# The width of the token groups in a feed-forward part: 424 columns in place of 472

### Which function is being tuned?

```python
# block 1: softmax-weighted sum over 7 earlier tokens, per head
x_unf = x_pad[:, idx, :].reshape(B, S, K, H, group)
x = np.einsum('hk,bskhg->bshg', w, x_unf).reshape(B, S, D)
# block 2
theta = x @ w_theta
y = einsum('ts,bsd->btd', w_tok_r, x*cos(theta)) + einsum('ts,bsd->btd', w_tok_i, x*sin(theta))
u = x + y
x = u + np.maximum(u @ w_ch, 0.0)
# block 3, whose second half is the feed-forward part
h = x.transpose(0, 2, 1) @ U @ V
u = x + h.transpose(0, 2, 1)
out = u + np.maximum(u @ w_ch1, 0.0) @ w_ch2
```

### Which lines change?

`FW`, the width of a token group, goes from 472 to 424. `FG`, the number of groups, follows: ten in place of nine, with 408 columns in the last in place of 448. Every tile of the feed-forward part that has `FW` in its shape (`half`, `v_raw`, `v_s`, `moved`, `hid_h`, `hid_l`, `res`, `full_h`, `full_l`) gets narrower, a filler that keeps two of them at their address grows, and `v3` and `out` in DRAM are laid out in ten groups. There are 20 units in place of 18. Nothing else changes.

```diff
 FT = FF // P
-FW = 472
+FW = 424
 FG = -(-SEQ // FW)
```

### What does the profiler show before the change?

How to read it: one execution, slowest core, us unless ns; L and a number is a source line. 1 busy time by engine, 2 the same in 40 slices (tenths; PEclk the granted TensorE clock), 3 DMA queues, 4 the chain that set the end, 5 groups by cost and what they waited for, 6 DMA issues and landing times.

```text
span 2698.0 us, 35271 instructions
## 1 busy us (share of the span) xinstructions
PE 2691.9 (100%) x14117; PEld 2494.4 (92%) x14117; DVE 2160.8 (80%) x2481; ACT 1082.1 (40%) x1493; POOL 218.4 (8%) x272
## 2 busy tenths in 40 slices
PE   9999999999999999999999999999999999999999
PEld 7999999999999999999999999999999998888888
DVE  7988988899799799888888997997766885665655
ACT  6544433433433333343333334334232663343333
POOL 0111001001011011010010010110110210000000
PEclk9999999999999999999999999999999999999999
DMA  6879678678687687696696686776873210000000
GB/s 219 205 186 229 166 209 197 167 206 195 175 206 188 179 204 178 183 221 162 190 209 166 200 200 175 204 176 176 208 184 109 59 36 25 25 36 34 29 36 32
DMA packets 106642, 417.12 MB, mean 155 GB/s; under 512 B 11408, under 2 KB 33648, under 8 KB 106480
## 3 DMA queue, kind: packets, MB, share of 16 engines
q0 software_dynamic: 35200, 155.73, 32.3%
q1 hardware_dynamic: 71280, 259.14, 27.2%
HBM read 371.57 MB, written 38.93 MB: 152 GB/s over the span
## 4 chain that ended last, share of the span: by engine, by line
PE 99%; DVE 1%; ACT 0%; issue 0%; DMA 0%; DVEq 0%
PE bank L1431 24%; PE bank L1436 24%; PE bank L1432 24%; PE bank L1545 2%; PE bank L1549 2%; PE bank L1547 2%; PE bank L1546 2%; PE bank L1548 2%; PE bank L1568 2%; PE bank L1567 2%; PE bank L1569 2%; PE bank L1574 2%; PE bank L1573 2%; PE bank L1466 1%; PE bank L1376 1%; PE bank L1372 1%
## 5 line engine op out<-in xcount | busy, mean ns | idle before, releaser
L1431 PE MATMUL bank<-w_h,z_op 128*128 128x448 f32 (+1 forms) x3465 | 1227.8, 354 | 0.7 <-ACT z_op L720 0.6
L1432 PE MATMUL bank<-w_l,z_op 128*128 128x448 f32 (+1 forms) x3465 | 1226.4, 354 | 0.0
L1436 PE MATMUL bank<-w_h,z_op 128*128 128x448 f32 (+1 forms) x3465 | 1199.6, 354 | 0.0
L666 ACT ACTIVATE w_h<-w_raw 128x1344 fp32r<-128x1344 f32 (+1 forms) x385 | 486.0, 1262 | 1011.4 <-PE bank L1436 864.7
L1431 PEld LDWEIGHTS bank<-w_h,z_op 128*128 128x128 f32 x3465 | 651.0, 188 | 42.1 <-issue 1.2
L1436 PEld LDWEIGHTS bank<-w_h,z_op 128*128 128x128 f32 x3465 | 650.7, 188 | 41.6
L1432 PEld LDWEIGHTS bank<-w_l,z_op 128*128 128x128 f32 x3465 | 651.0, 188 | 40.7
L1067 DVE TENSOR_TENSOR w_l<-w_raw,w_h 128x1344 fp32r<-128x1344 f32 (+1 forms) x385 | 567.0, 1473 | 62.3 <-ACT w_h L666 61.8
L627 POOL DMA_DIRECT2D w_raw<-in_w_tok x220 | 193.3, 903 | 1843.3 <-DVE w_l L1067 1107.3
L1294 DVE SCALAR_TENSOR_TENSOR hid_l<-bank,hid_h 128x472 fp32r<-128x472 f32 (+1 forms) x216 | 139.8, 647 | 185.5 <-ACT hid_h L920 183.4
L920 ACT ACTIVATE hid_h<-bank 128x472 fp32r<-128x472 f32 (+1 forms) x216 | 121.7, 563 | 278.3 <-PE bank L1549 277.9
(11 more groups left out here) (168 smaller groups left out, 2916.4 us busy)
## 6 DMA issues: line engine op xcount, KB each, us to landing
w_raw<-in_w_tok SPq DMA_DIRECT2D x220, 672.0 KB, 4.7
w_raw<-in_w_tok POOLq DMA_DIRECT2D x220, 672.0 KB, 6.7
z_raw<-z_out SPq DMA_DIRECT2D x85, 576.0 KB, 6.7
z_out<-zf SPq DMA_DIRECT2D x65, 384.0 KB, 5.9
x_win<-in_xin SPq DMA_DIRECT2D x21, 585.0 KB, 7.2
out<-res SPq DMA_DIRECT2D x16, 708.0 KB, 3.1
ends<-u_l POOLq DMA_DIRECT2D x44, 96.0 KB, 2.2
v_raw<-in_v SPq DMA_DIRECT2D x9, 177.0 KB, 3.7
```

What stands on the lines that cost most here:

```text
L666: nc.scalar.activation(w_h[:, s % WRING, :, 0:n], w_raw[:, SLOT[s], :, 0:n], ACT.Copy).then_inc(wh_ready, 1)
L1431: mm(to, zh, w_h[:, slot, k, 0:n], start=(k == 0 and not goes_on), stop=False, skip_group_check=goes_on)
L1432: mm(to, zh, w_l[:, slot, k, 0:n], start=False, stop=False, skip_group_check=goes_on)
L1436: return mm(to, zl, w_h[:, slot, k, 0:n], start=False, stop=(k == KC - 1), skip_group_check=goes_on)
```

### How fast was the old version?

| | before |
|---|---|
| time, median of 3 (range) | 2700.82 us (2700.58 to 2701.03) |
| profiled execution, span | 2698.0 us |
| PE busy | 2691.9 us, 100%, 14117 matmuls |
| PE weight load busy | 2494.4 us, 92% |
| DVE busy | 2160.8 us, 80%, 2481 instructions |
| ACT busy | 1082.1 us, 40%, 1493 instructions |
| chain that ended last | PE 99%, DVE 1% |

### Faster or slower?

Change in run time: +0.14%.

The changed kernel takes 2704.25 us (median of 21 runs) and the kernel before 2700.36 us (21 runs, same chips): a ratio of 1.0014, 95% interval 1.0008 to 1.0020. It is 3.9 us slower, within the 0.2% that the prediction called no change, and 0.05 us above the top of its range.

What follows compares the result with a forecast made beforehand. TensorE was taken to bound the feed-forward part: 246 more matmuls at 5 ns add 1.2 us, the end and three low-rank matmuls save about 0.1 us each. Net 1 us slower: 2701.9 us, 8 in 10 between 2700.4 and 2704.2.

Steps and rivals of the forecast that it cites:

- no change within 0.2%: Whole kernel: 1 us slower, inside the bound of no change; chance 0.91, against 0.07 for slower and 0.02 for faster.
- TensorE bounds the part, and the other engines keep up: Feed-forward part: matmuls run back to back, 214 ns apart at 472 columns; the only wait on other engines, hid_l, totals 0.6 us.
- The way to 2709 us: Unit ends: fixed parts of VectorE and ScalarE no longer fit, each of 20 units begins 0.35 us late, giving about 2709 us.
- The narrower low-rank products: Steps ahead of the feed-forward part: the first pair's three low-rank matmuls save about 0.1 us.
- The end behind the last matmul: Kernel end: one addition and the store, at 408 columns in place of 448, save about 0.1 us.
- The weight loads set no floor: Matmul starts: 128x128 weight loads don't limit the distance, since the same loads go by every 147 ns at 320 columns.
- The fixed part, 5 ns a matmul and 1.2 us in all: Feed-forward part: each matmul costs about 5 ns beyond its columns, so 246 more matmuls add 1.2 us.
- by these numbers 424 columns take 193 ns, so the part goes from about 470.5 to 471.8 us: Feed-forward part: start distance taken as 0.44 ns a column plus about 5 ns fixed, from starts at 320 and 472 columns.

### Why was the prediction right on the verdict and short on the size?

The change made the kernel 3.9 us slower (2704.25 us against 2700.36 us; 3.4 us in a second session). The prediction said about 1 us slower, a range of 2700.4 to 2704.2 us, and no change within 0.2%. The verdict and the direction held. The main cause of the slowdown is that matmuls cost more, not that anything waits: the feed-forward part, back to back on TensorE in both kernels, went from 472.03 to 474.95 us, and less than half of that is the fixed part of the 246 new matmuls. The rest, and what the 22 steps ahead of the part lost, goes with the width and with the places of the tiles in SBUF, which the sum didn't have.

**TensorE bounds the part, and the other engines keep up: right.** With ten groups the waits for `hid_l` were 0.9 us in all (0.6 and 0.3), against 0.8 us before (0.6 and 0.2; the prediction read only the first of the two rows). The way to 2709 us that it named, each of the 20 units beginning 0.35 us late, didn't come about: there was no new wait at a unit's end. The narrower low-rank products were forecast to save 0.1 us in the steps; with tiles left in place the steps went from 118.68 to 118.54 us. The end behind the last matmul was forecast 0.1 us shorter and went from 3.63 to 3.58 us, counted from that matmul's start to the trace's last.

**The weight loads set no floor: right.** Starts at 424 columns lie 193.7 ns apart, and with 384 columns 175.2 ns apart.

**The fixed part, 5 ns a matmul and 1.2 us in all: right, as a term.** Between 384 and 472 columns, in tiles of one size, the distance goes from 175.21 to 214.25 ns, a line of 0.444 ns a column and 4.9 ns fixed. Eleven groups of 384, with 492 matmuls more, cost 2.6 us in the part, 5.3 ns each. That the forecast hit 5 ns is partly luck. The two distances it worked from, 147 ns at 320 columns and 214 at 472, give 6.0 ns (1.5 us for the 246), and the eight distances that it read as 147 are 146.25 ns, which gives 3.7 ns (0.9 us). Measured from 432 columns in the same tiles (196.71 ns) in place of 384, the line to 472 columns has 7.3 ns fixed.

**The step that failed: "by these numbers 424 columns take 193 ns, so the part goes from about 470.5 to 471.8 us".** The sum took the distance for a straight line in the columns and for a thing that doesn't depend on where operands lie. Neither is so, and each is worth as much as the term forecast. (Both its figures for the part were too low, 470.5 against 472.03 us and 471.8 against 474.95; 1.5 us of that cancels in the difference.)

- At 424 columns, in a kernel that keeps every tile's old size and place, the distance was 193.47 ns, 0.5 ns above that line; over 2214 matmuls that is 1.15 us. With the 1.2 us of the fixed part it makes up the 2.40 us by which the part grew there (472.03 to 474.43 us).
- Narrower tiles move everything that lies behind them. In the changed kernel's own tiles the distance is 193.66 ns, and the part 0.5 us longer again (474.95 us).
- The same shift reaches the 22 steps ahead, which the prediction took as fixed but for three matmuls. They went from 118.54 us with the old places to 119.33 us, 0.8 us: 0.57 us in the products of `u_h` and `u_l`, 0.16 in those of `ends` and 0.12 in those of `vt_h` and `vt_l`; the others gave 0.05 us back.

The sum: 2.4 + 0.5 + 0.8 us, less 0.15 us by which the steps fell at the old places (0.06 us of it in the three narrower low-rank products) and 0.05 us at the end, is 3.5 us, between the two measured differences of the medians, 3.9 and 3.4 us. The profile shows 1.0 us more ahead of the steps; 0.8 us of it was one wait at 506 us that took only 0.2 us in a second profile of the same kernel, so its length belongs to the execution.

That the places of the tiles matter is shown, not argued. The same ten groups of 424 columns in tiles of 432 took 472.34 us for the part and 0.3 us over the kernel before as a whole. The kernel before in tiles of 480 took 469.83 us for the part, in place of 472.03. And TensorE alone, with no other engine at work, takes 186.7 to 193.4 ns for the same 424 columns by where the moving operand begins, with nothing to wait for.

The Trainium skill, "TensorE: Matmul & The Clock Gate", section "Back-to-back issue gap", gives an isolated distance of the columns over 2.4 GHz and 2.5 ns at full clock; an estimate by it is 199.2 ns at 472 columns and 215.8 at 512. For a stream of weight loads and matmuls the same section has about 131 ns at 512 columns. The traces differ from both: 214.25 ns at 472 columns in this kernel, and 226.9 ns at 512 columns for float32r operands with TensorE alone, at full clock. An estimate by the 2.5 ns of that page of the Trainium skill would put the 246 matmuls at 0.6 us.

**What stays open.** The mechanism behind the places isn't known. In the kernel the distance also differs between products that read one tile (in the kernel before, 211.5 to 215.1 ns for three kinds of products of one quarter of `hid_h`), and what sets that, the weights, the bank or the matmul just before, wasn't separated. No run varied the place of the weights. With TensorE alone the patterns repeat every two, three, four, five or eight matmuls, with four weight tiles and two banks throughout, so their length tells nothing. The 0.5 ns by which 424 columns lie above the line at old places is a mean over many places, and likely no property of the number 424: with TensorE alone, the mean of eight places at 424 columns (191.6 ns) lies 0.6 ns below the line through 384 and 472. Whether the 256 byte period holds in the kernel wasn't tested.

### What carries over to other kernels?

When matmuls run back to back, a change of a tile's size is also a change of the places of all tiles behind it; keep the addresses (by unused columns) when one wants to know what the size itself does, and look at the start distances of parts that were not touched. A forecast of a distance from two other widths was off by 0.5 to 0.8 ns here (and by up to 5.8 ns with TensorE alone); take it as about 1 ns, which on 2000 matmuls is 2 us: as much as small regroupings bring, so the range must hold it. Where TensorE bounds the time, a few tile strides and shifts are cheap to try once the grouping stands; here 64 unused bytes and 8 unused columns in each tile were worth 2.5 us (0 to 4.9 by the interval), more than any regrouping tried.

### What did the runs show of the hardware that was not expected?

- With TensorE alone, the start distance of float32r matmuls depends on where the moving operand begins, nearly with a period of 256 bytes: 173.3 to 176.9 ns at 384 columns, 186.7 to 193.4 at 424, 193.3 to 200.0 at 432, and 213.0 to 213.5 at 472 but for 210.9 at 64 bytes. The period isn't strict: at 424 columns 64 bytes have 193.2 ns and 320 bytes 186.7. In the kernel's own trace a shift of 64 bytes moved the feed-forward part by 1.7 to 2.0 us (469.83 to 471.49, and back to 469.51).
- With TensorE alone it is the same to 0.01 ns with VectorE and ScalarE at work on SBUF, and in the kernel it repeats from one execution to the next (193.66 ns twice).
- Width is not a smooth cost: alone, 480 columns take 216.9 ns, 488 take 226.0 and 512 take 226.9, at the same place.
